# Seven products instead of eight in the second layer of a fused attention and two-layer kernel, and the first row of decay by a product with ones

**Trace summary.** One profiled execution on the slowest core, in us unless ns is written; L12 is line 12 of the kernel. 1 busy time (PEld: TensorE's weight loads), 2 busy tenths in 40 slices (PEclk: granted clock), 3 DMA queues, 4 the chain that ended last, 5 costly groups with the idle time before them and its releaser, 6 DMA issues.

```text
span 1090.7 us, 15390 instructions
## 1 busy us (share of the span) xinstructions
PE 1069.0 (98%) x5666; PEld 916.5 (84%) x5666; DVE 520.6 (48%) x1080; ACT 436.0 (40%) x934; POOL 302.2 (28%) x521
## 2 busy tenths in 40 slices
PE   4999999999999999999999999999999999999998
PEld 4998888888888888888899888888888888888897
DVE  4688777777662553433231344443343333343343
ACT  3777777777773222222221121222222222222232
POOL 2789887877762421000010122100000000000000
PEclk8999999999999999999999999999999999999999
DMA  5677788888753734222130343310100020010010
GB/s 121 163 197 205 189 219 213 210 209 207 208 146 99 232 88 143 70 97 77 49 107 2 96 136 87 97 30 0 50 29 0 1 73 1 1 54 1 1 39 20
DMA packets 124378, 108.11 MB, mean 99 GB/s; under 512 B 64080, under 2 KB 86608, under 8 KB 124304
## 3 DMA queue, kind: packets, MB, share of 16 engines
q1 hardware_dynamic: 123248, 106.88, 35.7%
q10 hardware_dynamic: 1056, 0.26, 0.1%
HBM read 78.72 MB, written 28.39 MB: 98 GB/s over the span
## 4 chain that ended last, share of the span: by engine, by line
PE 92%; DVE 3%; DMA 2%; ACT 1%; issue 1%; POOL 1%; SPq 0%; DVEq 0%; POOLq 0%
PE ps L992 19%; PE ps L994 19%; PE ps L993 18%; PE ps L1111 18%; PE ps L987 5%; PE ps L968 5%; PE ps L952 2%; PE ps L953 2%; PE ps L1005 2%; PE ps L930 2%; DVE pt L756 1%; DMA stage<-in_moe_w_gate_dram 1%; ACT pt L649 1%; DVE wgo L756 1%; PE ps L982 0%
## 5 line engine op out<-in xcount | busy, mean ns | idle before, releaser
L993 PE MATMUL ps<-acts,wgo 128*128 128x512 f32 (+1 forms) x460 | 169.2, 368 | 0.0
L994 PE MATMUL ps<-acts,wgo 128*128 128x512 f32 (+1 forms) x460 | 169.2, 368 | 0.0
L992 PE MATMUL ps<-acts,wgo 128*128 128x512 f32 (+1 forms) x460 | 169.1, 368 | 0.0
L756 DVE TENSOR_TENSOR hid<-gval,hid 128x512 fp32r<-128x512 f32 (+1 forms) x140 | 92.1, 658 | 90.1 <-ACT hid L743 51.5
L992 PE MATMUL ps<-acts,wv 128*128 128x512 f32 (+1 forms) x340 | 131.7, 387 | 0.0
L1111 PE MATMUL ps<-wgo,hid 128*128 128x512 f32 x540 | 130.8, 389 | 0.0
L994 PE MATMUL ps<-acts,wv 128*128 128x512 f32 (+1 forms) x340 | 125.7, 370 | 0.0
L993 PE MATMUL ps<-acts,wv 128*128 128x512 f32 (+1 forms) x340 | 125.4, 369 | 0.0
L741 ACT ACTIVATE sig<-ps 128x512 f32<-128x512 f32 (+1 forms) x80 | 44.4, 555 | 198.6 <-PE ps L994 198.6
L898 DVE TENSOR_SCALAR sig<-sig 128x512 f32<-128x512 f32 (+1 forms) x80 | 32.1, 401 | 186.3 <-ACT sig L741 186.3
L1111 PEld LDWEIGHTS ps<-wgo,hid 128*128 128x128 f32 x540 | 100.7, 188 | 20.5
(11 more groups left out here) (80 smaller groups left out, 1844.9 us busy)
## 6 DMA issues: line engine op xcount, KB each, us to landing
decay<-cum_scratch SPq DMA_DIRECT2D x64, 288.0 KB, 4.7
xp<-x_scratch SPq DMA_DIRECT2D x48, 256.0 KB, 4.1
x_scratch<-xo SPq DMA_DIRECT2D x64, 144.0 KB, 2.9
val_scratch<-gval SPq DMA_DIRECT2D x36, 256.0 KB, 2.7
vbuf<-val_scratch SPq DMA_DIRECT2D x36, 256.0 KB, 2.7
stage<-in_moe_w_out_dram SPq DMA_DIRECT2D x28, 256.0 KB, 4.1
rawv<-in_v_dram SPq DMA_DIRECT2D x32, 128.0 KB, 2.5
y_scratch<-yev SPq DMA_DIRECT2D x4, 1024.0 KB, 5.2
```

Source lines behind the costliest of these rows:

```text
L756: return nc.vector.tensor_tensor(dst, src, hi_part.bitcast(F32), ALU.subtract)
L992: nc.tensor.matmul(o, w(0), x(0), start=start, stop=False)
L993: nc.tensor.matmul(o, w(0), x(1), start=False, stop=False)
L994: return nc.tensor.matmul(o, w(1), x(0), start=False, stop=stop)
```

**Timings so far.**

- time, median of 3 runs: 1091.74 us (1090.6 to 1091.87)
- profiled execution, its own time: 1092.45 us
- its span: 1090.7 us
- granted TensorE clock, mean: 0.995
- TensorE busy: 1069.0 us, 98%
- VectorE busy: 520.6 us, 48%
- ScalarE busy: 436.0 us, 40%
- GpSimd busy: 302.2 us, 28%
- chain that ended last: PE 92%, DVE 3%, DMA 2%

**Computes.**

```python
# q, k, v: (4, 8, 576, 64), f: (4, 8, 576), all float32
scores = q @ k.T / sqrt(64)
cum = cumsum(log(clip(f, 1e-4, 1)))                    # per head, over the sequence
scores = where(causal, -1e9, scores + cum[:, None] - cum[None, :])
x = (softmax(scores) @ v), heads side by side          # 2304 tokens x 512
x = (sigmoid(x @ w_gate) * (x @ w_val)) @ w_out        # hidden width 1536
h = x @ w_in                                           # 2304 x 512 by 512 x 2048
g = where(h > 0, h, exp(min(h, 0)) - 1)
out = g @ w2_out                                       # 2048 x 512
```

**Patch.**

1. The first head's decay is no longer loaded: TensorE multiplies a row of ones by the first head's row of sums, and ScalarE copies the result from PSUM twice. For the first head GpSimd doubles k ahead of the mask.
2. The second layer runs in two phases. In the first, tokens go in 3 blocks of 768 (two columns of 384) and hidden features in 8 pairs (j and j + 8). The 2 x 2 x 2 product of blocks (halves of the 512 inputs: chunks 0 and 2 against 1 and 3) is made of seven products of sums, each of 2 x 3 matmuls of 384 columns, in place of eight. Sums of weights and of activations are made by GpSimd before they are cut, and the seven results are combined by ScalarE (two copies), VectorE (five additions) and GpSimd (two). The activation is then relu of -h, exp of minus that, and one VectorE operation, and it goes to a scratch in DRAM. In the second phase the hidden blocks are loaded back, cut, and multiplied by the output weights. The output weights are cut during the last block.

The core of the diff:

```diff
-    ORDER2 = [2, 0, 1, 3, 4]
+    ORDER2 = [0, 1, 2, 3, 4]
+    TB = 384
+    NB = TOK // (2 * TB)
+    PAIR = U2 // 2
+    NP = NB * PAIR
+    PRODUCTS = range(7)
+    LO_POOL = 4
+    EXP_AT = {(0, 0): 1, (1, 1): 2, (1, 0): 3, (0, 1): 4}
...
+        def bank(p, k):
+            return (0, 2, 1, 3, 6, 7, 4, 5)[(7 * p + k) % 8]
...
 sync
+            def store_g(p, row, col):
+                sp.wait_ge(s_elu, 4 * p + EXP_AT[row, col])
+                sp.dma_start(g_r[row, j, :, t0:t0 + TB], out_block(p, row, col)
+                             ).then_inc(s_gst[p % 2][2 * row + col], 16)
+            def load_g(n):
...
+                i = n % 4
+                sp.dma_start(xp[:, i // 2, i % 2, 0:w], g_d[u, :, t0:t0 + w]).then_inc(s_gld[i], 16)
-            load_decay(0)
             load_decay(1)
...
 gpsimd
-                hide(s, 4)
-                double_k(s)
+                if s == 0:
+                    double_k(s)
+                    hide(s, 4)
+                else:
+                    hide(s, 4)
+                    double_k(s)
+            for p in range(NP):
+                b, j = divmod(p, PAIR)
+                if j == 0 and b > 0:
+                    y_lo(b, 5)
+                    y_lo(b, 6)
+                if b == 0 and j in CUT_A2:
+                    w_sums(CUT_A2[j])
+                if b + 1 < NB and j == 4:
+                    y_early_sums(b + 1)
+                if b + 1 < NB and j == 5:
+                    y_t2(b + 1)
+                    y_t4(b + 1)
+                if b == NB - 1:
+                    for c in CUT_OUT.get(j, []):
+                        out2_hi(c)
+                pool.wait_ge(s_u, 5 * p + U_3)
+                pool.wait_ge(s_v, 2 * p + 2)
+                u2, m2 = out_block(p, 0, 1), out_block(p, 1, 1)
+                nc.gpsimd.tensor_tensor(u2, u2, m2, ALU.add).then_inc(s_c, 1)
+                nc.gpsimd.tensor_tensor(m2, m2, out_block(p, 1, 0), ALU.add).then_inc(s_c, 1)
+                if j == PAIR - 1 and b + 1 < NB:
+                    y_lo(b + 1, 4)
...
 scalar
+            def y_hi(b, k):
+                if b > 0:
+                    act.wait_ge(s_m, 7 * (PAIR * b - 1) + k + 1)
...
+                    nc.scalar.copy(y_op(k, q, 0), y_fp(b, k, q)).then_inc(s_yhi, 1)
+            def exp(p, row, col):
...
+                nc.scalar.activation(e, out_block(p, row, col), ACT.Relu, scale=-1.0).then_inc(s_neg, 1)
+                act.wait_ge(s_neg, at_)
+                nc.scalar.activation(e, e, ACT.Exp, scale=-1.0).then_inc(s_ex, 1)
+            def first_decay():
+                act.wait_ge(s_row0, 1)
+                for a in range(2):
+                    nc.scalar.copy(decay[:, 0, a, :], row0).then_inc(s_first, 1)
+            for p in range(NP + 1):
+                b, j = divmod(p, PAIR)
+                if p > 0:
+                    exp(p - 1, 1, 0)
+                if p < NP:
+                    act.wait_ge(s_m, 7 * p + 1)
+                    need(act, s_gst[p % 2][0], 16 * (p // 2))
+                    nc.scalar.copy(out_block(p, 0, 0), ps[:, bank(p, 0), 0:TB]).then_inc(s_v, 1)
+                if p > 0:
+                    exp(p - 1, 0, 1)
+                if p == NP:
+                    break
+                ahead = j == PAIR - 1 and b + 1 < NB
+                if j == 0 and b > 0:
+                    y_hi(b, 5)
+                    y_hi(b, 6)
+                if ahead:
+                    y_hi(b + 1, 0)
+                act.wait_ge(s_m, 7 * p + 3)
+                need(act, s_gst[p % 2][3], 16 * (p // 2))
+                nc.scalar.copy(out_block(p, 1, 1), ps[:, bank(p, 2), 0:TB]).then_inc(s_v, 1)
+                if ahead:
+                    y_hi(b + 1, 1)
+                    y_hi(b + 1, 2)
+                    y_hi(b + 1, 3)
...
+                exp(p, 0, 0)
+                exp(p, 1, 1)
+                if ahead:
+                    y_hi(b + 1, 4)
...
 vector
+            def add(p, dst, first, k):
+                dve.wait_ge(s_m, 7 * p + k + 1)
+                nc.vector.tensor_tensor(dst, ps[:, bank(p, k), 0:TB], first, ALU.add).then_inc(s_u, 1)
+            def elu(p, row, col):
+                dve.wait_ge(s_ex, 4 * p + EXP_AT[row, col])
+                o = out_block(p, row, col)
+                nc.vector.scalar_tensor_tensor(o, exp_block(row, col), -1.0, o, ALU.add, ALU.max).then_inc(s_elu, 1)
...
 tensor
+            def spread_row():
+                pe.wait_ge(s_dec, 4)
+                pe.wait_ge(s_ones, 1)
+                for lo, hi in ((0, S - 512), (S - 512, S)):
+                    last = nc.tensor.matmul(row0[:, lo:hi], ones[0:1, 0:P], cs[0:1, lo:hi], start=True, stop=True)
+                last.then_inc(s_row0, 1)
+            def hidden(p, products_):
+                b, j = divmod(p, PAIR)
+                for k in products_:
+                    operands_ready(pe, p, k)
+                    bank_free(7 * p + k)
+                    o = ps[:, bank(p, k), 0:TB]
+                    for q in range(2):
+                        last = three(o, lambda lo: w_op(j, k, lo)[:, q * P:(q + 1) * P],
+                                     lambda lo: y_op(k, q, lo), q == 0, q == 1)
+                    last.then_inc(s_m, 1)
...
+            hidden(0, PRODUCTS[3:])
+            for p in range(1, NP):
+                hidden(p, PRODUCTS)
             for tj in range(len(ORDER2)):
-                for u in range(1, U2):
-                    hidden(tj, u)
-                    elu_down(tj, u - 1)
-                if tj + 1 < len(ORDER2):
-                    hidden(tj + 1, 0)
-                elu_down(tj, U2 - 1)
+                for u in range(U2):
+                    elu_down(tj, u)
```

More of the change, by code:

```diff
@@ L62, in fused_kernel @@
     N_EARLY = U1 * EARLY_TILES
-    STORED = [ORDER1.index(t) for t in ORDER2]
+    TB = 384
[4 more added lines that the diff above has]
+    LO_POOL = 4
+    W_SUM = {2: 1, 3: 2, 1: 3, 6: 4}
+    Y_SUM = {2: (1, 3), 3: (2, 4), 1: (5, 6), 5: (7, 8)}
+    EXP_AT = {(0, 0): 1, (1, 1): 2, (1, 0): 3, (0, 1): 4}
+    U_2, U_3, U_11, U_21, U_12 = range(1, 6)
+    assert TOK == 2 * TB * NB and NK == 4
     q_d = q.rearrange("b h s d -> (b h) s d")
@@ L88, in fused_kernel @@
         wv = sb("wv", [P, U1, 2, T], F32R)
+        with ExitStack() as second:
+            late_acts = second.enter_context(nc.sbuf_tensor("late_acts", [P, 2, 2 * NK * T], F32))
         acts = [sb(f"acts{i}", [P, 2, NK, T], F32R) for i in range(2)]
@@ L94, in fused_kernel @@
         yev = sb("yev", [P, NK, T], F32)
+        with ExitStack() as second:
+            late_vbuf = second.enter_context(nc.sbuf_tensor("late_vbuf", [P, 2 * T], F32R))
         vbuf = sb("vbuf", [P, 2, T], F32)
@@ L204, in fused_kernel @@
         s_yst = sem("s_yst")
[L205 to L208, removed]
+        s_ysrc = [sem(f"s_ysrc{i}") for i in range(2)]
+        s_ysum = sem("s_ysum")
+        s_yhi = sem("s_yhi")
+        s_ylo = sem("s_ylo")
+        s_yplo = sem("s_yplo")
+        s_wsum = sem("s_wsum")
+        s_ahi = sem("s_ahi")
+        s_alo = sem("s_alo")
+        s_m = sem("s_m")
+        s_v = sem("s_v")
+        s_c = sem("s_c")
+        s_u = sem("s_u")
+        s_ex = sem("s_ex")
+        s_neg = sem("s_neg")
+        s_elu = sem("s_elu")
+        s_gst = [[sem(f"s_gst{i}{at_}") for at_ in range(4)] for i in range(2)]
+        s_ohi = sem("s_ohi")
+        s_olo = sem("s_olo")
+        s_gld = [sem(f"s_gld{i}") for i in range(4)]
         s_g2hi = sem("s_g2hi")
@@ L467, in _ @@
                         loads_for(CUT_GO.get(j + 1, []))
-                    if ti == len(ORDER1) - 1:
-                        loads_for(CUT_2[j])
                     visit = FIRST1 + ti + 1
[L471 to L475, removed]
+                    if 1 <= j <= NK and 3 <= visit < len(VISITS):
+                        load_x(visit, j - 1)
                     if j == 1 and ti > 0:
                         store_y(ti - 1)
-            store_y(len(ORDER1) - 1)
+                    if ti == len(ORDER1) - 1:
+                        if j in (1, 3):
+                            load_y(0, j // 2)
+                        if j in LOAD_A:
+                            load_pair(LOAD_A[j])
+            for p in range(NP):
+                b, j = divmod(p, PAIR)
+                if p == NP - 1:
+                    for n in range(4):
+                        load_g(n)
+                for row, col in EXP_AT:
+                    store_g(p - 1, row, col)
+                if p == 0:
+                    load_pair(7)
+                    store_y(len(ORDER1) - 1)
+                if b + 1 < NB and j in (2, 3):
+                    load_y(b + 1, j - 2)
+                if b == NB - 1:
+                    loads_for(CUT_OUT.get(j + 1, CUT_OUT2[0] if j == PAIR - 1 else []))
+            for row, col in EXP_AT:
+                store_g(NP - 1, row, col)
             for tj in range(len(ORDER2)):
@@ L510, in hide @@
                     return
-                if t >= QT - 2:
```

(121 more changed lines are left out.)

317 lines of the change are left out of this document (234 added, 83 removed).

**Estimate beforehand.** The prediction took TensorE as the bound in the second layer. Its terms were 1091.7 - 22 (products) - 5 (start) + 8 (block changes) + 4 (entering, leaving, last tile) = 1077 us; it predicted 1076 us, range 1066 to 1087.

**After the run.** New time over old: 0.9965, so close to no change.

| | before | after |
|---|---|---|
| time, median of 14 runs each | 1091.86 us | 1088.08 us (1085.03 to 1091.17) |
| ratio, 95% interval | | 0.9965 (0.9956 to 0.9974) |
| profiled execution, its own time | 1092.45 us | 1091.17 us |
| its span | 1090.7 us | 1089.4 us |
| granted TensorE clock, mean | 0.995 | 0.986 |

The kernel is 0.35% faster; 1076 us had been forecast.

What follows compares the result with a forecast made beforehand.

Steps and rivals of the forecast that it cites:

- the way to slower: Second layer's pairs: engine ring takes over 8.5 us instead of 7.3, giving back 29 us, about 1101 us; slower 0.07.
- TensorE's saving: Second layer's hidden products: 1008 of 384 columns at 0.173 us, 175 us instead of 197, 22 us less.
- The start: Kernel start: of GpSimd's wait until 13.84 us for the first decay row, three to six us go; 5 taken.
- The steady pair fits in 7.3 us: Second layer's hidden pairs: ScalarE's ten passes take 6.2 us of a pair's 7.3, so it keeps up on average.
- some 4 us too long for ScalarE, and late low parts of products 5 and 6: 4 us a change, 8 us.: Two token-block changes: 14 more ScalarE casts and six GpSimd low parts each; 4 us a change, 8 us added.
- entering, leaving and the short units of the last tile: Second layer: entering and leaving both phases, and last-tile units whose loads queue behind a 1 MB store, add about 4 us.

**Why the prediction was wrong.**

The forecast was 1076 us (1066 to 1087), the measurement 1088.08 us (ratio 0.9965, 0.9956 to 0.9974). The direction was right, the size was not. (The terms of the forecast add up to 1077, not 1076, and the 1101 us given there for the way to slower leave out the 4 us for entering and leaving.)

**The main cause.** At the two changes of token block TensorE waited for the low parts of the new block's activations, and VectorE's were late in part because GpSimd, making its own at the same time, slowed its operations from 0.55 to 1.35 us: with GpSimd's cut to 8 columns the kernel took 1080.0 us, 8 us less. The second layer's hidden products save 22.4 us of TensorE, and about the same is given back where the work changes over: 17.2 us at the two changes of token block, 7.7 us from the last pair to the end, nearly all of it where the first phase meets the second, 2.8 us at the entry and in small waits of the first block (27.7 us in the profiled execution, which is 3 us slower than the median). With all casts and low parts of the two block changes cut to 8 columns the kernel took 1076.2 us, 12 us less. What is left of the whole change is its first part: the row of decay by a product with ones alone, in the kernel before, took 1086.8 us beside 1092.15 us.

**Step by step.**

- TensorE's saving, 22 us from 0.173 us for a product of 384 columns: right. Starts in the trace are 0.173 us apart, and the pairs run at 7.28 us where nothing disturbs them.
- The start, 5 us by not waiting for the first row of decay: right, 5.06 us in the trace and 5.3 us by the run with that part alone.
- The steady pair fits in 7.3 us, and the rival, a ring of engines (the chain of copies, sums and activations that frees a pair's buffers) over 8.5 us, didn't come: the forecast was right. Where the ring keeps up, GpSimd's first addition comes 7.28 us after the one of the pair before and 2.5 us behind the same matmul, so TensorE sets the pace; while it was catching up it came after 6.62 us. In three of the four pairs in which GpSimd also makes sums for the next block it came after 8.4 us; TensorE didn't wait there, but a part of the delay was left at the block changes.
- **The step that failed: "some 4 us too long for ScalarE, and late low parts of products 5 and 6: 4 us a change, 8 us."** The changes cost 17.2 us. The length of ScalarE's casts had nothing to do with it: with its 28 casts cut to 8 columns the kernel took 1088.7 us, no less than the changed kernel. (Its place in the chain is not excluded: ahead of the new block's first low parts VectorE waited 0.32 us for an exponential of ScalarE's.) The longest queue was on VectorE, and the product that waited was number 3 (2.6 us at each change), whose low part is VectorE's; at the first change number 0 had waited 1.8 us before it. I had added up busy times engine by engine, each at its undisturbed length. VectorE's operations with two inputs in SBUF take 0.55 us alone and 1.35 us while GpSimd runs one, so where they meet the two engines' loads had to be added to each other. With GpSimd's low parts alone cut the kernel took 1080.0 us, 8 us less, the low parts for product 3 were back at 0.55 us on VectorE, and the product waited at most 1.0 us.
- Mis-sized: entering, leaving and the short units of the last tile, "about 4 us". It was 10.5 us in the profiled execution, nearly 7 of it at the phase change, and TensorE waited nowhere in the last tile. At the phase change VectorE stood in its own order behind a weight whose load was issued behind the last stores. With two loads put ahead of those stores the kernel took 1084.6 us, 3.5 us less, and the stretch from the last pair to the end was 5.3 us shorter than in the trace of the changed kernel.
- Not in the forecast at all: the granted clock fell to half (1.2 GHz) at each of the three places, and a product of 384 columns took 0.32 us instead of 0.173. At the block changes that looked like the missing term and was not. With the idle time of the two block changes filled by throwaway matmuls the clock stayed full there and the kernel took 1087.9 us, as without them, because the products that would have run sooner had operands that came later still. At the phase change it did cost: the stretch from the last pair to the end took 208.2 us with 6.8 us of half clock behind the wait, 206.7 and 207.1 us in two other runs with 3.4 us of it, and 205.2 and 205.4 us in two where the clock stayed full behind the same wait.

The Trainium skill, "SBUF — State Buffer", section "SBUF: two separate sides", says that VectorE with two SBUF inputs and GpSimd share a pair of ports as an exclusive lock, held for a whole instruction. The trace agrees: VectorE's operations with one input in PSUM keep their 0.55 us beside GpSimd, those with two in SBUF go to 1.35 us, 0.8 us more, where a GpSimd operation alone takes 1.0.

What stays open: how the 7.1 us between the runs with GpSimd's low parts cut (10.7 us for the two changes) and with everything cut (3.6 us) divide between ScalarE's casts, which matter perhaps once GpSimd is out of the way, the length of VectorE's low parts, and their place in its order behind the activations of the pair before. ScalarE's casts alone moved 0.4 us. Nor was it tried whether other orders, or low parts all on one engine, would be better.

**What to carry to other kernels.**

When a change saves products but adds work to other engines, look not at the mean load of a steady step but at the places where operands in a single buffer must be renewed: there each engine's order decides, and a saving of 22 us can go in three such places. Add VectorE's operations with two SBUF inputs and GpSimd's together, as if they were one engine, before concluding that both keep up. That is a little too much (where they took turns, one operation of each took 1.27 us, against 0.47 and 0.97 from start to start when each runs alone) but far nearer than taking each by itself. Of a half clock behind a wait, ask first whether the next operands were there at all: where they weren't it cost nothing that the times show, and where they were it cost up to 3 us.

**What the runs showed of the hardware.**

- VectorE's low parts and activations of 128 x 384 fp32 with both inputs in SBUF: 0.55 us alone, 1.34 to 1.38 us beside a GpSimd addition or subtraction, whose own time went from 1.0 to 1.31 us. VectorE's additions with one input in PSUM: 0.55 us in both cases (0.56 at 763.72 us, beside GpSimd's undisturbed 1.00).
- The granted clock fell to 1.2 GHz from about 751.5 us on, after TensorE had worked almost without a break until 748.9 us and idled for 2.0 us; it stayed there, with more waits between, until about 755, and was at half again from about 758.4 us, within the wait of 2.6 us, until about 765. The clock doesn't follow from the wait alone: behind the gap of 2.9 to 3.1 us at the phase change it was at half for 6.8 us in the changed kernel, for 3.4 us in two other runs and not at all in two more.
- The pace of fp32r matmuls with new weights each time was 0.227 us for 512 columns, 0.173 us for 384 and 0.120 us for 256: columns at 2.4 GHz plus 0.013 us in all three.
